# Weight pieces split at other steps of the first chunk, and output stores issued by ScalarE

## The edit

In the first chunk pieces 8 and 9 are split at step 4 and not 3, 10 and 11 at 7 and not 5, 12 and 13 at 9 and not 7, 14 and 15 at 11 and not 9. In phase two `out_store` moves from SyncE's program into ScalarE's: in `batch` it stands after the exponentials of the step in which the tile is copied, in the last batch right behind each copy. It still waits for the copy's semaphore.

```diff
-        PIECES_AT = {0: [4, 5], 1: [6, 7], 3: [8, 9], 5: [10, 11], 7: [12, 13], 9: [14, 15]}
+        PIECES_AT = {0: [4, 5], 1: [6, 7], 4: [8, 9], 7: [10, 11], 9: [12, 13], 11: [14, 15]}
...
         @block.sync
-            def out_store(st, shift, i, order=range(NT)):
-                k, t = st[1] + shift, order[i]
-                need2(sp_, "osb_a", st, shift, i + 1)
-                if t == CT:
...
-                else:
-                    sp_.dma_start(out_v2[k % 2, st[0] + k // 2, tok(t), :], osb[t][:]).then_inc(o_out[t], 16)
...
-                    f = fill_at(n - 1, st, first, last)
-                    if f and f[0][0] == "OUT":
-                        out_store(st, -1, f[0][1])
                     for k, shift in twos_at(n, 3, first, last):
                         if not (last and shift == 0):
                             write_turned(st, shift, k)
...
             batch((0, 7), last=True, more=False)
-            for i in range(NT):
-                out_store((0, 7), 0, i, OUT_LAST)
...
         @block.scalar
+            def out_store(st, shift, i, order=range(NT)):
+                k, t = st[1] + shift, order[i]
+                need2(act, "osb_a", st, shift, i + 1)
+                if t == CT:
+
+                    for x in range(2):
+                        act.dma_start(out_v2[x, st[0] + k // 2, tok(t), :], osb[t][x * TAIL : (x + 1) * TAIL, :]).then_inc(ot_out, 16)
+                else:
+                    act.dma_start(out_v2[k % 2, st[0] + k // 2, tok(t), :], osb[t][:]).then_inc(o_out[t], 16)
...
                     if last and n - 1 == 20:
                         output(st, 0, 0, out_bank_last(0), OUT_LAST)
+                        out_store(st, 0, 0, OUT_LAST)
...
                     for u in together(n, last):
                         exponentials(st, u, last)
+                    if fill_at(n - 1, st, first, last):
+                        f, shift = fill_at(n - 1, st, first, last)
+                        if f[0] == "OUT":
+                            out_store(st, shift, f[1])
...
             batch((0, 7), last=True)
             for i in range(1, NT):
                 output((0, 7), 0, i, out_bank_last(i), OUT_LAST)
+                out_store((0, 7), 0, i, OUT_LAST)
```

More of the change, by code:

```diff
@@ L707, in load_y @@
                     sp_.dma_start(y_in[:, kt, 0:S], y_v2[k % 2, st[0] + k // 2].rearrange("(k p) s -> p k s", p=P)[:, kt, :]).then_inc(y_ld[kt], 16)
-            def out_store(st, shift, i, order=range(NT)):
-                k, t = st[1] + shift, order[i]
-                need2(sp_, "osb_a", st, shift, i + 1)
-                if t == CT:
-                    for x in range(2):
-                        sp_.dma_start(out_v2[x, st[0] + k // 2, tok(t), :], osb[t][x * TAIL : (x + 1) * TAIL, :]).then_inc(ot_out, 16)
-                else:
-                    sp_.dma_start(out_v2[k % 2, st[0] + k // 2, tok(t), :], osb[t][:]).then_inc(o_out[t], 16)
             def write_turned(st, shift, k):
```

## What the kernel has to compute

```
x   = softmax_d(q) @ (softmax_s(k)^T @ v)         # 8 batches, 8 heads, S=576, d=64 -> x: 8 x 576 x 512
xn  = (x - mean) / sqrt(var + 1e-6) * g_ln
x   = x + relu(xn @ w_ch1) @ w_ch2                # 512 -> 2048 -> 512
w   = softmax of the two largest of x @ w_gate    # 4 experts, top 2
out = sum over experts e of w_e * causal_attention(x wq_e, x wk_e, x wv_e) @ wo_e
```

## The kernel as it stood

| | |
|---|---|
| time, median of 3 (range) | 1230.61 us (1229.38 to 1231.84) |
| the profiled execution's own time | 1228.85 us |
| its span | 1226.7 us |
| busy over the span: PE, DVE, ACT, POOL | 1199.0 (98%), 668.6 (55%), 390.7 (32%), 219.2 (18%) us |
| 1060 to 1100 us: PE, DVE, ACT, POOL busy | 38.23, 29.50, 20.44, 22.99 us of 40 |
| granted TensorE clock, 80 to 85 and 85 to 90 us | 0.91 and 0.75 |
| granted TensorE clock, 90 to 150 us | 1.00 |

### One profiled run, no edit

One profiled execution on the slowest core, in us unless ns is written; L12 is line 12 of the kernel. 1 busy time (PEld: TensorE's weight loads), 2 busy tenths in 40 slices (PEclk: granted clock), 3 DMA queues, 4 the chain that ended last, 5 costly groups with the idle time before them and its releaser, 6 DMA issues.

```text
span 1226.7 us, 19131 instructions
## 1 busy us (share of the span) xinstructions
PE 1199.0 (98%) x7010; PEld 998.3 (81%) x7010; DVE 668.6 (55%) x1701; ACT 390.7 (32%) x887; POOL 219.2 (18%) x244
## 2 busy tenths in 40 slices
PE   8999999999999999999999999999998999999998
PEld 7878888888888888888888888888887888878875
DVE  6775465366365365366356332321358777776762
ACT  4652131131131121121221211112254554555455
POOL 3541000000000000000000000002136565455322
PEclk9999999999999999999999999999999999999999
DMA  8831640450460370280270140150058787887762
GB/s 186 203 107 41 133 67 14 126 84 6 112 108 5 82 138 5 74 146 2 76 142 5 39 102 2 35 128 27 12 159 215 194 233 210 254 236 194 191 177 78
DMA packets 346314, 133.39 MB, mean 109 GB/s; under 512 B 242544, under 2 KB 330608, under 8 KB 346224
## 3 DMA queue, kind: packets, MB, share of 16 engines
q1 hardware_dynamic: 345696, 132.18, 44.8%
q10 hardware_dynamic: 528, 0.00, 0.0%
HBM read 72.49 MB, written 42.86 MB: 94 GB/s over the span
## 4 chain that ended last, share of the span: by engine, by line
PE 84%; DVE 5%; SPq 3%; ACT 3%; DMA 3%; issue 1%; POOL 1%; DVEq 0%; ACTq 0%; POOLq 0%
PE hb L1583 30%; PE yb L1671 30%; PE sc L1583 12%; PE ob L1829 4%; PE pa L1600 3%; SPq L727 1%; PE pa L1591 1%; PE sc L1795 1%; DMA pt<-turned 1%; PE tb L1795 1%; ACT prob L1094 1%; SPq L577 1%; DMA ksb<-in_k_dram 0%; DVE prob L1520 0%; DVE px L1502 0%
## 5 line engine op out<-in xcount | busy, mean ns | idle before, releaser
L1362 DVE SCALAR_TENSOR_TENSOR hid_lo<-hb,hid_hi 128x512 fp32r<-128x512 f32 x144 | 99.6, 692 | 388.3 <-ACT hid_hi L972 388.3
L972 ACT ACTIVATE hid_hi<-hb 128x512 fp32r<-128x512 f32 x144 | 85.9, 597 | 609.8 <-PE hb L1583 609.8
L1671 PE MATMUL yb<-hid_hi,w_hi 128*128 128x512 f32 x576 | 227.0, 394 | 2.0 <-DVE hid_lo L1362 2.0
L1583 PE MATMUL hb<-xn_hi,w_hi 128*128 128x512 f32 (+1 forms) x580 | 228.1, 393 | 0.7 <-DVE xn_lo L1421 0.7
L1583 PE MATMUL hb<-xn_lo,w_hi 128*128 128x512 f32 (+1 forms) x580 | 225.1, 388 | 0.0
L1583 PE MATMUL hb<-xn_hi,w_lo 128*128 128x512 f32 (+1 forms) x580 | 225.0, 388 | 0.0
L1671 PE MATMUL yb<-hid_hi,w_lo 128*128 128x512 f32 x576 | 224.9, 390 | 0.0
L1671 PE MATMUL yb<-hid_lo,w_hi 128*128 128x512 f32 x576 | 224.8, 390 | 0.0
L1583 PEld LDWEIGHTS hb<-xn_hi,w_hi 128*128 128x128 f32 x580 | 108.9, 188 | 26.3 <-issue 2.9
L1671 PEld LDWEIGHTS yb<-hid_hi,w_hi 128*128 128x128 f32 x576 | 108.4, 188 | 24.7 <-issue 2.4
L1583 PEld LDWEIGHTS hb<-xn_hi,w_lo 128*128 128x128 f32 x580 | 108.9, 188 | 22.8
(11 more groups left out here) (223 smaller groups left out, 1792.6 us busy)
## 6 DMA issues: line engine op xcount, KB each, us to landing
qx<-in_q_dram SPq DMA_DIRECT2D x32, 288.0 KB, 5.2
ksb<-in_k_dram SPq DMA_DIRECT2D x8, 1024.0 KB, 5.8
vsb<-in_v_dram SPq DMA_DIRECT2D x32, 256.0 KB, 4.9
stage<-in_moe_w_ch_dram SPq DMA_DIRECT2D x16, 512.0 KB, 4.1
xn_lo<-ksb SPq DMA_DIRECT2D x128, 64.0 KB, 2.0
y_scratch<-ysb SPq DMA_DIRECT2D x32, 256.0 KB, 2.9
ysb<-xsb SPq DMA_DIRECT2D x128, 64.0 KB, 2.1
out_dram<-osb SPq DMA_DIRECT2D x32, 256.0 KB, 4.4
```

The source lines that it names most:

```text
L972: act.activation(HID[f % 2][0][:], hb[f % 2][:], ACT.Relu).then_inc(sems["hhi_a"], 1)
L1362: dve.scalar_tensor_tensor(out=lo[:], in0=hb[f % 2][:], scalar=0.0, in1=plain(hi[:]), op0=ALU.max, op1=ALU.subtract).then_inc(sems["hlo_v" ...
L1583: ins = pe.matmul(dst, l, r, start=(n == 0), stop=(n == len(terms) - 1))
L1671: ins = pe.matmul(yb[j][:], l, r, start=(f == 0 and m == 0 and not first), stop=(f == FT - 1 and m == 2), skip_group_check=True)
```

## Forecast, written ahead of the run

TensorE was taken as busy nearly throughout, so only changes to its waits count. From 1230.6 us, 3 us won in the first chunk and net zero from the stores gave 1227.6; predicted 1227.5 us, range 1224.3 to 1231.5.

## Timing with the edit

About level: a run takes 0.28% less time than it did.

| | before | after |
|---|---|---|
| median (range) | 1230.43 us (1228.10 to 1233.18), 9 executions | 1227.88 us (1222.31 to 1229.59), 9 executions |
| ratio after / before | | 0.9972, 95% interval 0.9958 to 0.9985 |
| span of the profiled execution | 1226.7 us | 1220.2 us |

The kernel became faster by 0.28% (0.15% to 0.42%). The profiled execution after is the fastest of its nine (1222.31 us), 5.6 us under the median, so its 6.5 us shorter span must not be read as the gain.

The account below looks back on a forecast made before the run.

Parts of the forecast that it names:

- The copies: First chunk: VectorE's four query-maximum copies take 4.71 us beside GpSimd's pieces 10 and 11; some 3.9 us are lost.
- Idle time and clock: First chunk: TensorE idles 2.04 us for hidden tile 6, then twelve matmuls lose 1.82 us at a lower granted clock.
- The sum: First chunk: of 2.04 + 1.82 = 3.86 us not all comes back; 3 us counted as won.
- Two deductions of about 1 us each: First chunk: pieces 8 and 9 delay the key exponentials' chain, and the next token sums wait, about 1 us each.
- a new wait ahead of the token sums: First chunk's end: normalized sums, behind hidden tile 7 on VectorE, make the next token sums wait about 1 us.
- Pieces 8 and 9: First chunk: they now stand ahead of the key exponentials and delay that chain by about 1 us.
- The output stores: Second phase: 48 issues at 0.43 us put an estimated 21 us on ScalarE, mostly in its waits for TensorE.
- net zero, two either way: Second phase: moving the stores to ScalarE gains and costs equally, give or take 2 us.
- The microsecond that they were to cost in the last batch: Last batch: a store issue ahead of ScalarE's copies of turned tiles, on the chain, costs perhaps 1 us.
- The microsecond that SyncE's relief was to bring: Second phase: SyncE carries turned blocks alone; of TensorE's 4.5 us waiting for them perhaps 1 us goes.
- The rival that was named: Second phase: slower ScalarE issues delay evictions, 0.5 to 0.8 us per batch over eight; about 1233 us; slower: 0.12.

## Review

### Why the prediction was right, and which of its terms were off

The main cause of the measured outcome is the collision in the first chunk between GpSimd's subtraction of weight pieces 10 and 11 and VectorE's four tiny copies. It sits on a chain through VectorE and ScalarE for which TensorE has to wait. With the pieces moved alone the kernel took 1227.01 us against 1231.32 us (ratio 0.9966, 0.9955 to 0.9977); the whole change measured 0.9972 (0.9958 to 0.9985), and the stores moved alone 1.0003 (0.9989 to 1.0017). In a profile of the changed kernel with pieces 10 and 11 alone put back to their old step, the copies took 5.21 us and not 0.85, TensorE waited 3.22 us, and the matmuls behind the wait ran slowly again.

- **The copies.** That they were held up by GpSimd and would fall from 4.71 us to about 0.8 was right: 0.85 us. In the trace of before, GpSimd works on piece 10 from 72.84 us for 2.38 us and on piece 11 from 75.16 for 2.41; the first copy runs from 73.35 to 75.27 us and the second from 75.30 to 77.62, each ending as a piece does, though each moves only 32 x 72 elements; the third takes 0.19 us. So here one engine waited until the other's instruction was over. The Trainium skill, "SBUF — State Buffer", section "SBUF: two separate sides", states such a rule: VectorE, in a two-port mode or with two SBUF inputs against a GpSimd instruction that reads SBUF, and GpSimd take one shared pair of ports as an "exclusive lock", and whichever starts first holds it for the whole instruction. The trace agrees: each of the two GpSimd instructions starts before the copy that it holds up (72.84 and 73.35 us, 75.16 and 75.30 us). In the changed kernel the scaling of tokens, whose first input is in PSUM, takes 0.76 us for two beside piece 10 (at 86.04 us) and 0.76 us with GpSimd idle (at 93.31 us): it is not held up.

- **Idle time and clock.** The prediction counted 2.04 us of TensorE waiting for hidden tile 6, the seventh of the 16 tiles of the hidden layer, and, as a loss of its own, 1.82 us of slow matmuls behind the wait (4.57 us for twelve that usually take 2.75). The granted clock did fall: 0.56 in 84 to 85 us and 0.50, the level of 1.2 GHz, in 85 to 87 us, after 2.04 us of idling; in the changed kernel it stays at 1.00 from 78 to 95 us, past an idle 0.57 us. But that the slow matmuls cost time is the step that the traces do not bear out. The token sums behind them also need the normalized key-value sums (`kv`) of VectorE, which come at the end of the delayed chain (copies, query subtraction, ScalarE's exponentials, tile 6, transposes, tile 7). Timeline of `kv` and the token sums, kernel before, then after:

```profile
86.61 0.88 DVE L1173 TENSOR_TENSOR kv<-pa,krs 64x256 f32<-64x256 f32 x2
...
87.63 1.13 PE L1600 MATMUL pa<-kv,qx 128*128 128x130 f32 x8
```

```profile
83.41 0.88 DVE L1174 TENSOR_TENSOR kv<-pa,krs 64x256 f32<-64x256 f32 x2
...
84.43 1.13 PE L1601 MATMUL pa<-kv,qx 128*128 128x130 f32 x8 [0.57 <-DVE kv L1174]
```

`kv` is finished at 87.49 us before and 84.29 after, and the token sums start 0.14 us later both times, as they do, within 0.01 us, in the six other kernels profiled. So the slow matmuls fill time in which TensorE would have waited for `kv`, as it does for 0.57 us after. From VectorE's part of hidden tile 5 to the end of the token sums the four copies and 13.95 us more pass in seven of the eight kernels (14.08 in one), with slow matmuls or without.

- **The sum.** Two deductions of about 1 us each were named, for pieces 8 and 9 and for a new wait ahead of the token sums. From 2.04 + 1.82 = 3.86 us they leave 1.9 us and not the 3 us that were counted. They are not two losses: both are the one chain. What came back is what the chain lost in length: 3.86 us of the copies (4.71 less 0.85), less 0.69 us for pieces 8 and 9, with 0.03 us by which the changed kernel was ahead at hidden tile 3, is the 3.20 us measured between the two traces. That the copies' excess and 2.04 + 1.82 are the same 3.86 us was luck, and with one of the two deductions it gives about the 3 us that the chain gave.

- **Pieces 8 and 9.** Their move was priced at about 1 us on the chain, since 3.7 us of ScalarE's work now stand ahead of the key exponentials. From ScalarE's part of hidden tile 3 to VectorE's part of tile 5 pass 13.52 us before (56.59 to 70.11) and 14.21 after (56.56 to 70.77): 0.69 us more. From ScalarE's part of tile 2 it is 0.86 us more (18.79 and 19.65), but in the trace of before that part began late, right behind a weight cast that had waited 1.76 us for its transfer. With 10 and 11 put back but 8 and 9 late, the stretch from tile 2 to the end of the token sums grew by 1.36 us over before (38.81 against 37.45), which is this 0.86 and the 0.50 by which the copies took longer (5.21 against 4.71). Leaving 8 and 9 early, on the other hand, gained just 0.31 us, because in that execution they held up three other copies. In the time of the whole kernel the placement of this pair is not seen: ratio 0.9968 with them early, 0.9966 late.

- **The output stores.** Moving them was forecast at "net zero, two either way", and with them moved alone that was right: ratio 1.0003, by its interval at most 1.4 us faster or 2.1 us slower. The terms under it were less good. There are 40 issues, not 48, and they take ScalarE 0.34 us (32 of them) and 0.58 us (8), 15.5 us together where 21 were put. The microsecond that they were to cost in the last batch is not to be seen: from TensorE's last visible wait for turned blocks to the last store pass 89.0 us before and 89.1 after. The microsecond that SyncE's relief was to bring is not shown either. Leaving out the first seven batches' stores altogether brought a ratio of 0.9987 (0.9973 to 1.0001), so what they cost there is an estimated 1.6 us (0.0013 of 1230.92 us), and it may be nothing. TensorE's visible waits for turned blocks, in 220 us of phase two, are 2.6 to 3.1 us in three kernels with the stores on SyncE, 1.8 to 2.9 in three with them on ScalarE, and 1.1 with the first seven batches' left out. That leans towards a small relief, but the ranges overlap, it is one execution each, and no gain in time shows. The rival that was named, ScalarE issuing more slowly and every output step delaying the next eviction for 4 us or more in all, did not come: ScalarE issues in 0.34 us.

- **The profile after.** Its stretch from the first store to the last is 3.2 us shorter (258.0 against 261.2 us), and it would have been natural to credit the stores. With the stores on ScalarE that stretch took 258.0, 261.4 and 260.7 us in three kernels (265.2 in a fourth, which put tiny transfers on SyncE besides and whose profiled execution was its slowest), and with them on SyncE 261.2, 261.6 and 259.8 us in three: they overlap. What made that one execution quick was not traced to one thing.

How much of the 4.3 us between the medians of the kernel with the pieces moved alone and of before lies beyond the 3.2 us seen in the first pair of traces is not certain. Part of it has a reading: in executions that come to hidden tile 2 about 2 us later the old placing costs more, because pieces 8 and 9 then also hold up small copies of the key maximum; from hidden tile 2 to the token sums it takes 38.1 us and not 37.45, against 34.45 with the pieces moved.

### What to carry to other kernels

Look beside every cheap instruction of VectorE whose duration is many times its usual one for a GpSimd instruction that ends with it; if the pair sits on a chain that TensorE waits for, moving the GpSimd work a step away wins what the chain gets shorter, up to TensorE's next own limit. Count slow matmuls behind a wait as a loss only if nothing else that TensorE needs next would have made it wait anyway. Taking DMA issues off a queue is worth at most what leaving them out would win, which one kernel, run a dozen times, bounds. And one trace on each side settles nothing under half a per cent: mark a point where the same work is done and compare stretches, over several kernels that share the part in question.

### What the runs showed that was not expected

TensorE's clock differs between executions at places that the edits do not touch. Windows of TensorE, in this order: the kernel before, the changed one, pieces moved alone, stores moved alone (columns as above).

```profile
20.00:40.00 20.00, 17.66 (x202) 1.00 0.51 155
...
1180.00:1220.00 40.00, 36.46 (x252) 1.00 0.29 86
```

```profile
20.00:40.00 20.00, 17.70 (x202) 1.00 0.46 154
...
1180.00:1220.00 40.00, 33.66 (x218) 1.00 0.24 80
```

```profile
20.00:40.00 20.00, 17.41 (x200) 1.00 0.46 146
...
1180.00:1220.00 40.00, 36.45 (x221) 0.91 0.18 62
```

```profile
20.00:40.00 20.00, 17.16 (x186) 0.91 0.48 148
...
1180.00:1220.00 40.00, 36.45 (x245) 0.96 0.27 80
```

Where the clock is 0.91 in 20 to 40 us, as in five of the eight profiles, the first chunk's 80 small key-value matmuls take 4.1 to 4.3 us instead of 2.70, and hidden tile 2 starts 1.0 to 2.4 us later than in the three others. In the nine executions of the changed kernel the mean granted clock runs from 0.999 (1222.31 and 1225.44 us) to 0.993 (1229.09 and 1229.59 us): most of the spread within one kernel goes with it. It was not found out what decides in which executions it dips.

The same store took ScalarE less time to issue than SyncE by the medians over all of them, 0.34 against 0.43 us. That is not a property of the two engines alone: the time on SyncE depends on when it issues. Issues of the stores in the kernel before, up to 1185 us, then from there on:

```profile
L717 SPq DMA_DIRECT2D out_dram<-osb x24: 429/654/1307, 963.0 to 1170.1; - x24
```

```profile
L717 SPq DMA_DIRECT2D out_dram<-osb x8: 332/335/362, 1198.0 to 1224.2; - x8
```

SyncE issues its last write of a turned block at 1184.1 us and the last load at 1186.4. While it has these to issue as well, a store takes it 0.65 us by the median, and 0.34 us after that, as long as on ScalarE throughout (0.34 us in both parts of the changed kernel). Why was not looked into.
